# Top-k attention, dense layer and experts on one core: scores computed five blocks ahead, two blocks in each of the first four steps

**Profiler page.** One profiled execution on the slowest core, in us unless ns is written; L12 is line 12 of the kernel. 1 busy time (PEld: TensorE's weight loads), 2 busy tenths in 40 slices (PEclk: granted clock), 3 DMA queues, 4 the chain that ended last, 5 costly groups with the idle time before them and its releaser, 6 DMA issues.

```text
span 1071.3 us, 21596 instructions
## 1 busy us (share of the span) xinstructions
PE 1002.0 (94%) x6952; PEld 831.1 (78%) x6953; DVE 818.3 (76%) x1744; ACT 737.9 (69%) x1390; POOL 712.7 (67%) x831
## 2 busy tenths in 40 slices
PE   3567799999999999999999999999998999999996
PEld 2345588888888888888878888888887788888875
DVE  7998999999999999999989999995154632232261
ACT  3778789888999999999988999998555111121140
POOL 2677988889889889889888898899452312211101
PEclk9755899999999999999999999999999999999999
DMA  9611335342333443332454333333482421111100
GB/s 327 238 78 79 118 119 176 114 155 104 133 103 146 162 136 126 138 115 84 149 170 139 116 114 119 101 119 117 159 327 84 144 103 50 47 42 39 39 20 20
DMA packets 42110, 130.46 MB, mean 122 GB/s; under 512 B 4064, under 2 KB 17376, under 8 KB 31776
## 3 DMA queue, kind: packets, MB, share of 16 engines
q1 hardware_dynamic: 38976, 119.57, 31.7%
q0 software_dynamic: 3040, 9.70, 2.7%
HBM read 111.43 MB, written 18.09 MB: 121 GB/s over the span
## 4 chain that ended last, share of the span: by engine, by line
PE 84%; ACT 6%; DVE 3%; issue 3%; DMA 1%; POOL 1%; SPq 1%; ACTq 0%; DVEq 0%; POOLq 0%
PE psum L581 8%; PE psum L563 8%; PE psum L609 8%; PE psum L548 7%; PE psum L702 6%; PE psum L704 6%; PE psum L703 6%; PE psum L610 6%; PE psum L611 6%; PE psum L628 6%; PE psum L630 6%; PE psum L629 6%; PE psum L734 2%; DMA wo_raw<-in_moe_w_out 1%; PE psum L651 1%
## 5 line engine op out<-in xcount | busy, mean ns | idle before, releaser
L1117 DVE MAX8 top<-work 128x8 f32<-128x576 f32 x432 | 304.1, 745 | 0.0
L1123 DVE MATCH_REPLACE8 work<-top,work 128x576 f32<-128x576 f32 x288 | 211.7, 743 | 0.0
L609 PE MATMUL psum<-x_parts,wi_hi 128*128 128x256 f32 x576 | 171.3, 297 | 0.0
L610 PE MATMUL psum<-x_parts,wi_hi 128*128 128x256 f32 x576 | 163.2, 283 | 0.0
L611 PE MATMUL psum<-x_parts,wi_lo 128*128 128x256 f32 x576 | 163.2, 283 | 0.0
L1492 POOL TENSOR_SCALAR pr<-sc,top 128x576 f32<-128x576 f32 x64 | 142.5, 2226 | 6.4
L581 PE MATMUL psum<-prT,vtok 128*64 128x128 f32 (+3 forms) x1600 | 117.1, 287 | 12.2 <-ACT prT L881 12.2
L563 PE MATMUL psum<-ident,pr 128*128 128x128 f32 (+1 forms) x720 | 99.6, 290 | 30.4 <-ACT sc L853 26.9
L581 PEld LDWEIGHTS psum<-prT,vtok 128*64 128x64 f32 (+1 forms) x1600 | 85.6, 144 | 52.0 <-issue 41.7
L548 PE MATMUL psum<-kT,qT 64*128 64x64 f32 (+3 forms) x640 | 116.0, 480 | 9.4 <-ACT sc L853 8.8
L1597 POOL DMA_INDIRECT out<-ys,dst_now x19 | 19.2, 1012 | 156.9 <-DVE ys L1319 154.9
(11 more groups left out here) (206 smaller groups left out, 2263.2 us busy)
## 6 DMA issues: line engine op xcount, KB each, us to landing
wo_ring<-wo_parts SPq DMA_DIRECT2D x72, 1024.0 KB, 4.8
wo_parts<-wo_ring SPq DMA_DIRECT2D x8, 1024.0 KB, 3.8
kT<-in_k SPq DMA_DIRECT2D x16, 288.0 KB, 3.4
qT<-in_q SPq DMA_DIRECT2D x16, 288.0 KB, 4.2
vtok<-in_v SPq DMA_DIRECT2D x16, 256.0 KB, 3.0
wo_raw<-in_moe_w_out SPq DMA_DIRECT2D x1, 4096.0 KB, 14.7
wi_raw<-in_moe_w_in SPq DMA_DIRECT2D x4, 1024.0 KB, 13.9
x_rows<-x2tok SPq DMA_DIRECT2D x16, 256.0 KB, 2.5
```

The source lines that it names most:

```text
L609: nc.tensor.matmul(ps[:, part, :], wi_hi[:, u, kk, f], hi, start=first, stop=False)
L610: nc.tensor.matmul(ps[:, part, :], wi_hi[:, u, kk, f], lo, start=False, stop=False)
L1117: nc.vector.max(top[:, at, 8 * r:8 * r + 8], sc[:, at, :] if r == 0 else work[:, t, :]).then_inc(topk_step, 1)
L1123: nc.vector.match_replace(work[:, t, :], top[:, at, 8 * r - 8:8 * r], sc[:, at, :] if r == 1 else work[:, t, :], TAKEN).then_inc(topk_step, 1)
```

**Starting point.**

- time, median of 3 runs: 1073.89 us (1073.86 to 1075.35)
- the profiled execution's own time: 1073.49 us
- its span in the profile: 1071.3 us
- busy: TensorE matmul, VectorE, ScalarE, GpSimd: 1002.0, 818.3, 737.9, 712.7 us
- granted TensorE clock, mean: 0.966
- granted TensorE clock, 40 to 120 us: 0.58 and 0.57
- TensorE busy in 0 to 120 us: 69.6 us

**Task.**

```python
scores = scale * np.matmul(q, k.transpose(0, 1, 3, 2))      # 4 x 8 x 576 x 576, head size 64
kth = np.partition(scores, -top_k, axis=-1)[..., -top_k:-top_k + 1]   # top_k = 32
scores = np.where(scores >= kth, scores, -1000000000.0)
attn = np.exp(scores - np.max(scores, axis=-1, keepdims=True))
attn = attn / (np.sum(attn, axis=-1, keepdims=True) + 1e-09)
x = np.matmul(attn, v)                                      # to 2304 tokens x 512
...
h = x @ w_in                                                # 512 x 2048
x = (np.maximum(h, 0.0) + np.log1p(np.exp(-np.abs(h)))) @ w_out
...
expert_idx = np.argmax(x @ w_gate, axis=1)                  # 8 experts
for e in range(E):
    mask = expert_idx == e
    h = np.maximum(x[mask] @ w1[e], 0.0)                    # 512 x 1024
    out[mask] = gate_w[mask, None] * (h @ w2[e])
```

**Change tried.** Scores are computed up to five blocks ahead instead of one (`scores_at`): step i of the first four does two blocks, the second at its end. `sc` gets four more places in `sc_more`. In steps -1 to 9 ScalarE's copied probabilities (`probs_out`) stand behind the exponentials. VectorE's reciprocals stand in round 1 of a block instead of round 2, and its reuse of `top` waits for the mask of three blocks before. In the first expert tile `count_late`, `slots_late`, `gate_exps(1)`, `relu(0)` and `xs_low(1)` have other places.

```diff
+        sc_more = phase("sc_more", [P, 8, SEQ])
...
-        AHEAD = 1
+        AHEAD, EXTRA = 5, range(4)
+
+        def scores_at(i):
+            return i + 1 + min(max(i, 0), len(EXTRA))
+
+        def sc_of(n):
+            m = n % (AHEAD + 2)
+            return sc[:, 2 * m:2 * m + 2, :] if m < 3 else sc_more[:, 2 * m - 6:2 * m - 4, :]
...
@@ TensorE
-            def scores(n):
+            def scores(n, turned):
...
-                if n >= 4:
-                    pe.wait_ge(transit_copied, n - 3)
+                if turned:
+                    pe.wait_ge(transit_copied, turned)
...
-                pe.wait_ge(scores_copied, 2 * min(n + 4, BLOCKS))
+                pe.wait_ge(scores_copied, 2 * min(scores_at(n + 2) + 1, BLOCKS))
...
-            for i in range(-AHEAD, TAIL):
+            for i in range(-1, TAIL):
                 late = is_block(i - 2)
+                n = scores_at(i)
...
-                elif is_block(i + AHEAD):
-                    scores(i + AHEAD)
+                elif is_block(n):
+                    scores(n, max(i - 2, 0))
...
                 if late:
                     times_v(i - 2)
+                if i in EXTRA:
+                    scores(n + 1, max(i - 1, 0))
...
-            count_late()
             turn_xs(1, 1)
             turn_h(0)
-            e_up(1, rank_first)
-            e_down(0, 0, rank_first, {KE // 2 - 1: slots_late, KE // 2: lambda: turn_h(1)}, halves=True)
+            e_up(1, rank_first, {(0, 1): count_late})
+            e_down(0, 0, rank_first, {KE // 2: lambda: turn_h(1), KE // 2 + 1: slots_late}, halves=True)
...
@@ ScalarE
-                if n >= 3:
-                    act.wait_ge(masked, 2 * (n - 3) + 2)
+                if n >= AHEAD + 2:
+                    act.wait_ge(masked, 2 * (n - AHEAD - 2) + 2)
...
-                    scores_out(i + AHEAD)
-                    if late:
-                        probs_out(i - 2)
+                    scores_out(scores_at(i))
                     if wo_unit(i) is not None:
                         split_wo(wo_unit(i))
                     if now:
                         exponentials(i - 1, 0)
                         exponentials(i - 1, 1)
+                    if late:
+                        probs_out(i - 2)
                     if wi_unit(i) is not None:
                         split_wi(wi_unit(i))
+                    if i in EXTRA:
+                        scores_out(scores_at(i) + 1)
...
-            gate_exps(1)
             e_relu_out(0)
             xs_out(1)
+            gate_exps(1)
...
@@ VectorE
                 if r == 0:
                     dve.wait_ge(scores_copied, 2 * n + t + 1)
+                    if n >= 3:
+                        dve.wait_ge(masked, 2 * (n - 3) + 2)
...
-                    if r == 2 and n > MLP_AT:
+                    if r == 1 and n > MLP_AT:
                         reciprocals(n - 2)
...
+            relu(0)
             dve.wait_ge(logits_copied, NT)
             choose(LAST, 1)
-            relu(0)
+            xs_low(1)
             gates(LAST, 1)
-            xs_low(1)
```

More of the change, by code:

```diff
@@ L447, in _ @@
                     load_wo(UNITS * up_at(i)[0] + up_at(i)[1])
-                n = i + AHEAD
+                n = scores_at(i)
                 if is_block(n) and last_use(n):
@@ L763, in _ @@
                 nc.tensor.transpose(chunks[:, t, FULL, :], ident[:], ident[:]).then_inc(transit_set, 1)
-            for i in range(-AHEAD, TAIL):
+            for i in range(-1, TAIL):
                 late = is_block(i - 2)
+                n = scores_at(i)
                 amid = {}
-                if up_at(i) and up_at(i)[1] == 0 and is_block(i + AHEAD):
-                    amid[0, k_last(up_at(i)[0])] = lambda: scores(i + AHEAD)
-                elif is_block(i + AHEAD):
-                    scores(i + AHEAD)
+                if up_at(i) and up_at(i)[1] == 0 and is_block(n):
+                    amid[0, k_last(up_at(i)[0])] = lambda: scores(n, max(i - 2, 0))
+                elif is_block(n):
+                    scores(n, max(i - 2, 0))
                 if up_at(i):
@@ L846, in scores_out @@
                 act.wait_ge(scores_ready, n + 1)
-                if n >= 3:
-                    act.wait_ge(masked, 2 * (n - 3) + 2)
-                at = n % 3 * 2
-                nc.scalar.mul(sc[:, at:at + 2, FULL * P:SEQ], ends.rearrange("p (t k) -> p t k", t=2), SCALE
+                if n >= AHEAD + 2:
+                    act.wait_ge(masked, 2 * (n - AHEAD - 2) + 2)
+                to = sc_of(n)
+                nc.scalar.mul(to[:, :, FULL * P:SEQ], ends.rearrange("p (t k) -> p t k", t=2), SCALE
                               ).then_inc(ends_copied, 1)
                 for t in range(2):
-                    nc.scalar.mul(sc[:, at + t, 0:FULL * P], psum[:, t, :], SCALE
+                    nc.scalar.mul(to[:, t, 0:FULL * P], psum[:, t, :], SCALE
                                   ).then_inc(scores_copied, 1)
@@ L860, in cut_off @@
                     act.wait_ge(transit_full, 2 * (n - 2) + t + 1)
-                nc.scalar.activation(pr[:, n % 2 * 2 + t, :], sc[:, n % 3 * 2 + t, :], ACT.Relu,
+                nc.scalar.activation(pr[:, n % 2 * 2 + t, :], sc_of(n)[:, t, :], ACT.Relu,
                                      bias=bias[:, n % 2, 1, t:t + 1], scale=-FAR).then_inc(cut, 1)
@@ L1029, in _ @@
                         cut_off(i - 1, t)
-                if is_block(i + AHEAD):
-                    scores_out(i + AHEAD)
+                if is_block(scores_at(i)):
+                    scores_out(scores_at(i))
                 if late:
@@ L1114, in maxima @@
                     dve.wait_ge(scores_copied, 2 * n + t + 1)
+                    if n >= 3:
+                        dve.wait_ge(masked, 2 * (n - 3) + 2)
                 else:
                     dve.wait_ge(topk_step, STEPS * n + (2 * r - 1) * 2 + t + 1)
-                nc.vector.max(top[:, at, 8 * r:8 * r + 8], sc[:, at, :] if r == 0 else work[:, t, :]
+                nc.vector.max(top[:, at, 8 * r:8 * r + 8], sc_of(n)[:, t, :] if r == 0 else work[:, t, :]
                               ).then_inc(topk_step, 1)
@@ L1123, in strike @@
                 nc.vector.match_replace(work[:, t, :], top[:, at, 8 * r - 8:8 * r],
-                                        sc[:, at, :] if r == 1 else work[:, t, :], TAKEN
+                                        sc_of(n)[:, t, :] if r == 1 else work[:, t, :], TAKEN
                                         ).then_inc(topk_step, 1)
@@ L1487, in mask @@
                     pool.wait_ge(cut, cuts_before(n) + t + 1)
-                    nc.gpsimd.tensor_tensor(to, sc[:, at, :], to, ALU.subtract).then_inc(masked, 1)
+                    nc.gpsimd.tensor_tensor(to, sc_of(n)[:, t, :], to, ALU.subtract).then_inc(masked, 1)
                     return
@@ L1491, in mask @@
                     pool.wait_ge(transit_full, 2 * (n - 2) + t + 1)
-                nc.gpsimd.tensor_scalar(to, sc[:, at, :], top[:, at, TOPK - 1:TOPK], OUT,
+                nc.gpsimd.tensor_scalar(to, sc_of(n)[:, t, :], top[:, at, TOPK - 1:TOPK], OUT,
                                         ALU.is_lt, ALU.mult).then_inc(mask_step, 1)
                 pool.wait_ge(mask_step, 2 * (n + 1) - cuts_before(n + 1) - (t == 0 and not cuts(n)))
-                nc.gpsimd.tensor_tensor(to, to, sc[:, at, :], ALU.add).then_inc(masked, 1)
+                nc.gpsimd.tensor_tensor(to, to, sc_of(n)[:, t, :], ALU.add).then_inc(masked, 1)
             def softplus(g, u):
```

**Outcome.** The kernel needs nearly the same time, 0.31% less.

| | before | after |
|---|---|---|
| time, median of 15 runs each | 1074.19 us | 1070.83 us (1069.74 to 1073.94) |
| ratio | | 0.9969, 95% interval 0.996 to 0.9978 |
| the profiled execution: own time, span | 1073.49, 1071.3 us | 1071.48, 1069.3 us |
| first matmul of the dense layer starts | 115.4 us | 117.6 us |
| the last of its up matmuls (the high part of the weights by the high part of x) starts | 808.7 us | 807.0 us |

The kernel is faster by 0.31%, 3.4 us; 14.8 us were forecast. In the profiled executions the span is 2.0 us shorter.

The account below looks back on a forecast made before the run. The prediction took VectorE to set the pace in the first ten steps and TensorE to be full from there on. Its terms, 7.3 + 2 + 4.5 + 1 = 14.8 us off 1073.9, gave 1059 us, range 1053 to 1067.

Parts of the forecast that it names:

- The main part: First ten steps: with exponentials first and scores waiting, VectorE loses most of its 8.3 us of waits; counted as 7.3 us.
- ScalarE's idle quarter: First ten steps: ScalarE's twice longer score copies fit in its idle time, but may give back 1 us.
- the start of the full part: Step 10 on: reciprocals one round earlier, about 2.8 us, shorten TensorE's 2.4 us wait for normalised probabilities; counted 2 us.
- Four score blocks less in the full part: Full steps: four blocks of scores, 5.5 us of TensorE, move to idle steps; 4.5 us after VectorE's possible cost.
- the engine that couldn't follow: Full steps: VectorE can't follow steps that much shorter for long and may cost 1 us.
- The first expert tile: The 1.3 us wait for one-hot rows is covered by other matmuls; slot tables may stall a gather; counted 1 us.
- The way to the other side: Extra score copies and late copied probabilities delay the full part 6 us, late slot tables 5 us: 1079 us; slower 0.04.

**Why the prediction was wrong.**

Of 14.8 us forecast, 3.4 us came. The main cause: in steps 2 and 3 the second score blocks were put into a closed chain of waits between TensorE and ScalarE, called the ring below, which sets the pace of the first ten steps, and they lengthened it by 3.9 and 3.8 us (steps of 14.3 and 14.1 us instead of 10.4 and 10.3). With second blocks in steps 0 and 1 only, the kernel took 1064.64 us beside 1075.0 us of the kernel before on the same chip, a ratio of 0.9911 against 0.9969 of the change; its full part (from step 10 on, attention and dense layer together) started 7.1 us earlier than in the changed kernel.

**The main part was to bring 7.3 us, from VectorE's eight waits of together 8.3 us for the exponentials. This step failed.** It took VectorE for the engine that sets the pace there. VectorE needs 9.9 us a block where nothing holds it, but a step of the kernel before took 11.25 us, and the chain of waits ran through TensorE's transposes and ScalarE's list, without VectorE from 28 to 105 us. That the exponentials placed first would take VectorE's waits away was right: with them ahead and without second blocks, VectorE was busy for 39.86 and 39.90 of 40 us in the two windows from 40 to 120 us. The full part then started 4.4 us earlier than before, and from dense unit 9 on it was 5.8 us ahead; that is less than the waits of 8.3 us, as the ring still took 10.3 us a step. What failed most is the sentence that the longer score copies fit in ScalarE's idle quarter and may give back 1 us: with the second blocks the full part started 6.6 us later than without (117.6 instead of 111.0 us), 2.2 us later than before. Idle time of one engine was counted, where a closed chain should have been followed: transposes, copied probabilities, product with v, scores, copied scores, and the next transposes. ScalarE and TensorE each idle in this chain because each waits for the other, and a second block (2.50 us of matmuls, 1.36 us of waiting for the copies ahead of it) makes the ring longer, however idle both are. The Trainium skill says in "Perfetto Trace Analysis", section "Identifying the Most-Contended Engine", to find the bottleneck engine by occupancy, for TensorE by MFU (the share of its peak rate) and its weight loads rather than by its matmul time. By busy time no engine of the ring was the most contended in the changed kernel: from 40 to 80 us VectorE was busy for 34.14 us, ScalarE for 32.29, TensorE's weight loads for 17.78 and its matmuls for 25.21, and the order of waits decided.

**TensorE was to win 2 us at the start of the full part, as the reciprocals come a round earlier. This failed as well.** With VectorE's reciprocals back in round 2, all else as changed, the kernel took 1070.59 us, a ratio of 0.9963 (0.9949 to 0.9976) against 0.9969. The reciprocals of block 9 start at 130.8 us in the kernel after and at 130.9 us before: in the kernel after VectorE waits 4.6 us there, longer than the round of 2.8 us by which they moved, for the sums of exponentials that ScalarE issues behind the first dense unit's results, and that unit is late by the ring. With the reciprocals at the same time as before, TensorE's 2.4 us of waiting is gone because TensorE itself comes 1.8 us later to the transposes behind them (133.8 instead of 132.0 us).

**Four score blocks less in the full part were to bring 4.5 us. The size was off, 2.1 us came.** TensorE did win 3.9 us by dense unit 60 of 64, from 0.4 us later than before to 3.5 us earlier. The forecast named VectorE as the engine that couldn't follow, at 1 us; GpSimd was the first, with 9.4 us a step back to back, and took back 1.8 us. With 2.23 us a step less on GpSimd from block 66 on (ScalarE cuts off both tiles of a block there), the kernel took 1068.49 us, a ratio of 0.9946; 4.0 us were kept at the end, and the chain of waits then ran through VectorE.

**The first expert tile was to bring 1 us. This stays open.** With this part of the change alone, the stretch behind the dense layer was 0.4 us shorter in the trace: of the 1.3 us that TensorE no longer waits for the one-hot rows, 0.9 came back as a longer wait for `hr`, the results of ReLU. The medians were 1073.36 against 1074.37 us, 1.0 us apart (0.2 to 2 us).

**The way to the other side** had the right mechanism in part: it said that the extra copies and the low clock delay the full part by 6 us and late slot tables stall the tiles by 5 us, to 1079 us in all. The delay was 2.2 us at the first dense matmul, as the exponentials ahead made the steps from block 3 on shorter (9.0 to 10.3 instead of 11.25 us). With the second blocks kept and the copied probabilities ahead of the exponentials again, the first dense matmul did come 5.7 us later than before, at 1074.97 us in all. No wait of TensorE for a gather shows behind 760 us.

The terms as measured in the traces are 0.4 us lost by the settled full part, 2.1 us won at the end and 0.4 us in the tile, together 2.1 us, which is the 2.0 us between the two spans. The medians differ by 3.4 us, because neither profiled execution is the median one: that of the kernel before took 0.7 us less than its median (1073.49 against 1074.19 us), that of the kernel after 0.65 us more (1071.48 against 1070.83). These 1.35 us belong to no term; the runs of one kernel spread wider than that, from 1069.74 to 1073.94 us for the kernel after, and identical code ahead of the full part came out 0.9 us apart in one pair of traces and 1.4 us in another. That also bounds how exactly the terms are known.

**What to carry to other kernels.**

Before work is moved into idle time, follow the chain of waits once around, from an instruction to the same one of the next step: what is put inside that ring costs its full length even when each engine in it idles for a good part of the time. Put work that is to be done early where nothing yet waits behind it, here steps 0 and 1. And when the full engine is relieved, look at the busy time of the next ones step by step: one at 9.4 us a step leaves 0.7 us to win of a step of 10.1 us (48 units in 483 us), whatever is removed from TensorE.

**What the runs showed of the hardware.**

The granted clock was at its low level (0.5, 1.2 GHz) from 76 to 124 us of the kernel after, while TensorE was busy for 29.44 of 40 us from 80 to 120 us, and rose to stay at 1.0 (2.4 GHz) only when the dense units followed each other. In the kernel before it rose at 117.7 us. The rise came 2.3 us after the first dense matmul in the kernel before, and 6.4, 6.1 and 2.3 us after it in the kernel after, the changed kernel without any second score blocks (one block a step) and the one with second blocks in steps 0 and 1 only. Ten transposes took 2.37 us at the low level and 1.26 us at the high one, so every matmul in the ring counts nearly twice there. Ahead of that there were only short spells at the high level: three in the kernel before, two in the kernel after, none in the kernel with one block a step. The first of them began at 39.2, 55.7, 51.3 and 40.4 us in the kernel before, the kernel after, the one with second blocks in steps 0 and 1, and the changed kernel with its reciprocals back in round 2. So it moves also between the kernel after and this last one, which run the same code up to there, and that may be what sets identical code 0.9 and 1.4 us apart; no run tested this. The Trainium skill, "TensorE: Matmul & The Clock Gate", section "What's actually happening", says that the point of transition depends on where the first matmul lands in a free-running window, and puts it at ±500 ns. The traces agree in so far as the point moved, but between those two kernels the first spell moved by 15.3 us, far more than that.

The column of the clock says 1.00 up to the first change that the trace holds, whatever the level was. In the kernel with one block a step that change is the rise at 117.1 us, and the column says 1.00 from 0 to 120 us, but the transposes at 42.80 us took 2.37 us, as at the low level elsewhere:

```profile
42.80 2.37 PE L573 MATMUL psum<-ident,pr 128*128 128x128 f32 x10 [1.56 <-ACT sc_more L865]
```

The durations of like matmuls tell the level where the column doesn't. The mean clock of that execution, 0.999, is too high for the same reason, and such a mean is no sign of a short time. It was 0.996 or more in three of the 15 runs of the kernel after, which took 1072.89 to 1073.94 us, where the other twelve took 1069.74 to 1073.12 us. With one block a step the two runs with 0.999 took 1067.4 and 1067.5 us, the two with 0.971 took 1066.4 us both. If such a mean always stands for a start without spells at the high level, as in the one trace, those runs were longer by their low clock; no trace shows this for more than the one.
